# First pair's maxima in two parts, and the query sums moved to the ends of odd halves

## The edit

The first pair's rough scores are made ahead of everything only in units 0 to 5 and 8, which hold all keys of the first three query tiles (384 queries; the first half needs 288). Their maxima become rows (`first_negated_max`, `first_max_rows`, `read_first_rows`), and the exact scores of half 0 wait for these. Units 6, 7, 9 and 10 of pair 0 are done within half 0, and their rows at its end (`second_max_rows`, `read_second_rows`); half 1 waits for them. The units of pair 1 move back accordingly: half 0 has 15 banks of rough scores instead of 14, half 1 has 15 instead of 9 (both with the two of the next pair's unit 0, where they stand). From half 2 on the units stay where they were. The sums of even and odd queries of pair 1 are done after the first maxima; those of pair 3 and later move from the end of an even half to the end of the odd half before it.

```diff
-        if h % 2 == 0:
-            ahead, units = 1, {0: (1,), 2: (2,), 4: (3,), LATE: (9,), 7: (4,), END: (5,)}
-            if h == 0:
-                units[0], units[1] = (0,), (1,)
+        if h == 0:
+            units = {0: ((0, 6),), 2: ((0, 7),), 4: ((1, 0),), LATE: ((0, 9), (0, 10)), 6: ((1, 1),), 7: ((1, 2),),
+                     END: ((1, 3),)}
+        elif h == 1:
+            units = {0: ((1, 4),), 2: ((1, 5),), 3: ((1, 6),), 4: ((1, 7),), LATE: ((1, 9), (1, 10)), 6: ((1, 8),),
+                     7: ((2, 0),)}
+        elif h % 2 == 0:
+            units = {0: ((1, 1),), 2: ((1, 2),), 4: ((1, 3),), LATE: ((1, 9),), 7: ((1, 4),), END: ((1, 5),)}
         else:
-            ahead, units = (2 if at == 7 else 1), {0: (6,), 2: (7,), 4: (8,), LATE: (10,), 7: (0,)}
-        return [("S", p + ahead, u) for u in units.get(at, ())] if p + ahead < NP else []
+            units = {0: ((1, 6),), 2: ((1, 7),), 4: ((1, 8),), LATE: ((1, 10),), 7: ((2, 0),)}
+        return [("S", p + ahead, u) for ahead, u in units.get(at, ()) if p + ahead < NP]
+
+    FIRST_UNITS = (0, 1, 2, 3, 4, 5, 8)
...
-    r_items = [("S", 0, u) for u in range(NU)] + [("TR", 0)]
+    r_items = [("S", 0, u) for u in FIRST_UNITS] + [("TRA", 0)]
...
+        if h == 0:
+            r_items.append(("TRB", 0))
...
-    FIRST = 2 * (NU - 1) + 1
+    FIRST = 2 * len(FIRST_UNITS)
...
+        def first_max_rows():
+            item = ("TRA", 0)
+            for freed in r_free[item]:
+                pe.wait_ge(*freed)
+            pe.wait_ge(s_nma, 1)
+            pe.wait_ge(d_eye, 16)
+            for j in range(3):
+                ins = nc.tensor.transpose(r_bank(item)[0:65, j * P:(j + 1) * P], nm2[:, 0, j, :], ident[:, :])
+            ins.then_inc(s_TRa, 1)
+
+        def second_max_rows():
+            item = ("TRB", 0)
+            for freed in r_free[item]:
+                pe.wait_ge(*freed)
+            pe.wait_ge(s_nm, 2)
+            for j in range(2):
+                ins = nc.tensor.transpose(r_bank(item)[0:65, j * P:(j + 1) * P], nm2[:, 0, 3 + j, :], ident[:, :])
+            ins.then_inc(s_TR, 1)
...
+                    pe.wait_ge(s_trca, 1)
+                else:
+                    pe.wait_ge(s_trc, 3 * p + 3)
                 pe.wait_ge(s_qs, p + 1)
                 pe.wait_ge(d_k[p % NB], 16 * (p // NB + 1))
+            if (h, kt) == (1, 0):
+                pe.wait_ge(s_trc, 3)
...
-        for u in range(NU):
+        for u in FIRST_UNITS:
             ring_item(("S", 0, u))
-        max_rows(0)
+        first_max_rows()
...
+                    if h == 0:
+                        second_max_rows()
...
+        def read_first_rows():
+            act.wait_ge(s_TRa, 1)
+            act.wait_ge(s_zero, 3)
+            act.copy(nmT[0:65, 0, 0:3 * P], r_bank(("TRA", 0))[0:65, 0:3 * P]).then_inc(s_trca, 1)
+
+        def read_second_rows():
+            bank = r_bank(("TRB", 0))
+            act.wait_ge(s_TR, 1)
+            act.copy(nmT[0:65, 0, 3 * P:4 * P], bank[0:65, 0:P]).then_inc(s_trc, 1)
+            act.copy(nmT[0:1, 0, 4 * P:SQ], bank[0:1, P:P + 64]).then_inc(s_trc, 1)
+            act.copy(nmT[64:65, 0, 4 * P:SQ], bank[64:65, P + 64:2 * P]).then_inc(s_trc, 1)
...
-        queries_round(1)
-        last_queries_round(1)
-        read_rows_of_max(0)
+        read_first_rows()
         for h in range(NH):
             p = h // 2
             for kt in range(KT):
                 if h and kt == BLOCKS[1][0]:
                     read_sums(h - 1)
                 exps(h, kt)
+                if (h, kt) == (0, 1):
+                    queries_round(1)
+                if (h, kt) == (0, 3):
+                    last_queries_round(1)
...
+            if h == 0:
+                read_second_rows()
...
+            j = 0 if p else 3
+            dve.tensor_reduce(nm2[:, b, j:4, 0:65:64], mx[:, b, j:4, :, :], AX.X, ALU.max, negate=True).then_inc(s_nm, 1)
...
+        def first_negated_max():
+            dve.wait_ge(s_red, red_at["S", 0, FIRST_UNITS[-1]] + 2)
+            dve.wait_ge(s_zero, 3)
+            dve.tensor_reduce(nm2[:, 0, 0:3, 0:65:64], mx[:, 0, 0:3, :, :], AX.X, ALU.max, negate=True).then_inc(s_nma, 1)
+
+        def reduce_items(items):
+            for item in items:
+                reduce_item(item)
+                if item == last_unit[item[1]]:
+                    negated_max(item[1])
...
-        for u in range(3):
+        for u in FIRST_UNITS:
             reduce_item(("S", 0, u))
+        first_negated_max()
         queries(1)
-        for u in range(3, NU):
-            reduce_item(("S", 0, u))
-        negated_max(0)
         for h in range(NH):
             p = h // 2
             if h >= 2:
                 normalize(h - 2)
             for kt in range(KT):
                 if kt == BLOCKS[1][0]:
-                    for item in s_items(h, LATE):
-                        reduce_item(item)
-                    if rows_at(h):
-                        negated_max(p + 1)
+                    reduce_items(s_items(h, LATE))
                     if h:
                         reciprocals(h - 1, 0)
-                for item in s_items(h, kt):
-                    reduce_item(item)
+                reduce_items(s_items(h, kt))
                 if h and kt == 7:
                     reciprocals(h - 1, 1)
                 if h == NH - 2 and kt == 1:
...
                     weights_lo((2, 4, 8).index(kt))
                 if h == NH - 1 and kt in (2, 4):
                     weights_lo(3 + (2, 4).index(kt))
-            for item in s_items(h, END):
-                reduce_item(item)
-            if h % 2 == 0 and p + 2 < NP:
-                queries(p + 2)
+            reduce_items(s_items(h, END))
+            if h == 0:
+                queries(2)
+            if h % 2 and p + 3 < NP:
+                queries(p + 3)
         normalize(NH - 2)
         weights_lo(W_EARLY - 1)
```

More of the change, by code:

```diff
@@ L158, in soft_moe_kernel @@
     s_qs, s_khr, s_qhr, s_bdq = sems("s_qs s_khr s_qhr s_bdq")
-    s_sum, s_last = sems("s_sum s_last")
+    s_sum, s_last, s_nma, s_TRa, s_trca = sems("s_sum s_last s_nma s_TRa s_trca")
     s_Sa, s_Sb, s_Sf, s_red, s_rec, s_nm, s_TR, s_trc = sems("s_Sa s_Sb s_Sf s_red s_rec s_nm s_TR s_trc")
@@ L216, in soft_moe_kernel @@
         r_items += s_items(h, END)
+        if h == 0:
+            r_items.append(("TRB", 0))
         if rows_at(h):
             r_items.append(("TR", h // 2 + 1))
+    last_unit = {item[1]: item for item in r_items if item[0] == "S"}
     t_at = {item: n for n, item in enumerate(t_items)}
     def banks_of(item):
-        return 1 if item[0] == "SUM" or item[0] == "S" and item[2] == NU - 1 else 2
-    FIRST = 2 * (NU - 1) + 1
+        return 1 if item[0] in ("SUM", "TRA", "TRB") or item[0] == "S" and item[2] == NU - 1 else 2
+    FIRST = 2 * len(FIRST_UNITS)
     FIRST_BANKS = (0, 1, 2, 3, 4, 5)
@@ L239, in soft_moe_kernel @@
                 freed_by[bank] = (s_sum, item[1] + 1)
-            elif item[0] == "TR":
+            elif item[0] == "TRA":
+                freed_by[bank] = (s_trca, 1)
+            elif item[0] in ("TR", "TRB"):
                 freed_by[bank] = (s_trc, 3 * item[1] + 3)
@@ L484, in max_rows @@
             pe.wait_ge(s_nm, 2 * p + 2)
-            if p == 0:
-                pe.wait_ge(d_eye, 16)
             lo, hi = r_bank(item, 0), r_bank(item, 1)
@@ L500, in scores @@
                     pe.wait_ge(s_sel, 2)
-                pe.wait_ge(s_trc, 3 * p + 3)
+                    pe.wait_ge(s_trca, 1)
+                else:
+                    pe.wait_ge(s_trc, 3 * p + 3)
                 pe.wait_ge(s_qs, p + 1)
                 pe.wait_ge(d_k[p % NB], 16 * (p // NB + 1))
+            if (h, kt) == (1, 0):
+                pe.wait_ge(s_trc, 3)
             lo, hi = (psum[:, k, 0:HALF] for k in t_slot(item))
@@ L980, in negated_max @@
                 dve.wait_ge(s_zero, 3)
-            dve.tensor_reduce(nm2[:, b, 0:4, 0:65:64], mx[:, b, 0:4, :, :], AX.X, ALU.max, negate=True).then_inc(s_nm, 1)
+            j = 0 if p else 3
+            dve.tensor_reduce(nm2[:, b, j:4, 0:65:64], mx[:, b, j:4, :, :], AX.X, ALU.max, negate=True).then_inc(s_nm, 1)
             dve.tensor_reduce(nm2[:, b, 4, 0:65:64], mx[:, b, 4, 0, :].unsqueeze(1).broadcast_to([P, 2, 3]), AX.X, ALU.max,
                               negate=True).then_inc(s_nm, 1)
+        def first_negated_max():
[7 more added lines that the diff above has]
+                    negated_max(item[1])
         def reciprocals(h, part):
```

## What the kernel has to compute

```python
B, H, S, D = q.shape                     # 4, 8, 1152, 64
q_pool = q.reshape(B, H, S // 2, 2, D).mean(axis=3)
scores = scale * np.matmul(q_pool, k.transpose(0, 1, 3, 2))
scores = scores - np.max(scores, axis=-1, keepdims=True)
attn = np.exp(scores)
attn = attn / (np.sum(attn, axis=-1, keepdims=True) + 1e-09)
x = np.matmul(attn, v)                   # 2304 tokens x 512 after merging heads
...
h = x @ w_in                             # then ELU, then @ w_out
...
                                         # soft mixture of 8 experts over the tokens
```

## Where the time went without the edit

| | |
|---|---|
| time, median of 3 runs | 983.91 us (982.5 to 984.06) |
| profiled execution | 982.52 us, span 980.6 us |
| PE busy, share of the span | 934.4 us, 95% |
| DVE / ACT / POOL busy | 539.3 (55%) / 410.0 (42%) / 362.3 us (37%) |
| PE busy in 0-10, 10-20, 20-28 us | 2.06, 6.18, 4.54 us |
| PE busy in 200-300 us | 97.58 of 100 us |
| DVE busy in 200-300 us | 68.65 of 100 us |
| granted TensorE clock in these stretches | 1.00 |
| chain that ended last | PE 82%, DVE 11%, issue 3% |

### Its profile

One profiled execution on the slowest core, in us unless ns is written; L12 is line 12 of the kernel. 1 busy time (PEld: TensorE's weight loads), 2 busy tenths in 40 slices (PEclk: granted clock), 3 DMA queues, 4 the chain that ended last, 5 costly groups with the idle time before them and its releaser, 6 DMA issues.

```text
span 980.6 us, 18804 instructions
## 1 busy us (share of the span) xinstructions
PE 934.4 (95%) x7322; PEld 718.6 (73%) x7322; DVE 539.3 (55%) x1026; ACT 410.0 (42%) x817; POOL 362.3 (37%) x263
## 2 busy tenths in 40 slices
PE   3999999999999999998999999999999999999795
PEld 2665566665656555655999999999999999999432
DVE  6767666676767666756564444444434444443333
ACT  2655555555555555547443332332323332332202
POOL 1788877878788878788000000000000000000000
PEclk9999999999999999999999999999999999999898
DMA  6022112222122122203410000010000000058995
GB/s 228 28 72 73 44 55 74 74 74 72 51 73 71 28 73 74 90 1 108 130 44 2 1 2 1 17 72 1 1 1 2 1 2 1 1 199 296 374 405 208
DMA packets 36135, 76.45 MB, mean 78 GB/s; under 512 B 2896, under 2 KB 11216, under 8 KB 36048
## 3 DMA queue, kind: packets, MB, share of 16 engines
q1 hardware_dynamic: 36048, 75.26, 22.1%
HBM read 70.53 MB, written 4.72 MB: 77 GB/s over the span
## 4 chain that ended last, share of the span: by engine, by line
PE 82%; DVE 11%; issue 3%; POOL 1%; DMA 1%; ACT 1%; POOLq 0%; ACTq 0%; DVEq 0%
PE psum L523 12%; PE psum L509 9%; PE psum L590 8%; PE psum L572 7%; PE psum L573 7%; PE psum L574 7%; PE psum L592 7%; PE psum L591 7%; DVE mx L962 5%; PE psum L507 4%; PE psum L475 3%; DVE mx L969 2%; PE psum L667 2%; DVE rinv L988 2%; PE psum L435 2%
## 5 line engine op out<-in xcount | busy, mean ns | idle before, releaser
L1237 POOL TENSOR_TENSOR acc<-acc,pt 128x576 f32<-128x576 f32 x220 | 312.9, 1422 | 63.5 <-ACT pt L789 38.4
L789 ACT ACTIVATE pt<-psum 128x576 f32<-128x576 f32 x288 | 183.0, 651 | 134.8 <-PE psum L510 134.8
L509 PE MATMUL psum<-qs,kraw 64*128 64x288 f32 x576 | 183.0, 404 | 0.0
L510 PE MATMUL psum<-qs,kraw 64*128 64x288 f32 x576 | 182.9, 403 | 0.0
L962 DVE TENSOR_REDUCE mx<-psum 128x1 f32<-128x512 f32 x256 | 162.1, 677 | 18.6 <-PE psum L475 17.8
L590 PE MATMUL psum<-gh,W 128*128 128x288 f32 x512 | 157.8, 308 | 0.0
L523 PE MATMUL psum<-pt,vs 128*64 128x288 f32 x1152 | 153.6, 411 | 0.0
L573 PE MATMUL psum<-xl,W 128*128 128x288 f32 x512 | 151.0, 295 | 0.0
L592 PE MATMUL psum<-gh,W 128*128 128x288 f32 x512 | 151.0, 295 | 0.0
L572 PE MATMUL psum<-xh,W 128*128 128x288 f32 x512 | 151.0, 295 | 0.0
L574 PE MATMUL psum<-xh,W 128*128 128x288 f32 x512 | 150.7, 294 | 0.0
(11 more groups left out here) (128 smaller groups left out, 1447.5 us busy)
## 6 DMA issues: line engine op xcount, KB each, us to landing
ring<-in_w SPq DMA_DIRECT2D x32, 1024.0 KB, 8.1
qraw<-in_qT SPq DMA_DIRECT2D x16, 576.0 KB, 4.8
kraw<-in_kT SPq DMA_DIRECT2D x16, 576.0 KB, 3.7
vs<-in_v SPq DMA_DIRECT2D x16, 576.0 KB, 3.9
out<-ob SPq DMA_DIRECT2D x9, 512.0 KB, 5.0
wst<-in_w_in SPq DMA_DIRECT2D x16, 256.0 KB, 2.7
wst<-in_w_out SPq DMA_DIRECT2D x16, 256.0 KB, 3.0
sel<-in_selection SPq DMA_DIRECT2D x1, 96.0 KB, 7.1
```

Source lines behind the costliest of these rows:

```text
L509: mm(lo, kraw[0:64, p % NB, keys], qs[0:64, p % NB, q], start=False, stop=True).then_inc(s_Ta, 1)
L510: mm(hi, kraw[64:P, p % NB, keys], qs[64:P, p % NB, q], start=False, stop=True).then_inc(s_Tb, 1)
L789: act.activation(pt[:, i % NPT, :, :], t_pair(("T", h, kt))[:, :, 0:HALF], ACT.Exp, scale=SCALE)\
L1237: pool.tensor_tensor(a, first, pt[:, i % NPT, :, :], ALU.add).then_inc(s_acc, 1)
```

## Timing with the edit

The edit saved 1.0% of the run time.

| | before | after |
|---|---|---|
| time, median | 983.98 us (982.5 to 985.15, 4 runs) | 973.97 us (973.03 to 974.95, 4 runs) |
| profiled execution's span | 980.6 us | 972.0 us |
| PE busy in 200-300 us | 97.58 us | 99.78 us |
| chain that ended last, PE / DVE | 82% / 11% | 93% / 3% |

The ratio is 0.9899, with a 95% interval of 0.9882 to 0.9916: 10.0 us faster, against 10.5 us predicted (973.4 us).

A forecast was written before the change was run, and what follows sets the result against it. At the start TensorE waits for VectorE; from half 1 on TensorE sets the pace, apart from one short wait in each pair. 983.9 - 4.3 (start) - 6.2 (steady part) = 973.4 us, range 969 to 979.5 us.

The forecast's parts named there:

- the steady part: Once in a pair TensorE's 0.6 us wait for the ring, caused by the sum of queries, goes away: 6.2 us.
- the start: Before half 1, where TensorE waits for VectorE: exact scores start 6 us earlier, of which 4.3 us are kept.
- Its size: Steady pairs: 0.45 us counted for each wait removed, in about 14 pairs, 6.2 us.
- The part that goes to waits for exponentials: Steady pairs: part of each 0.6 us wait would have been held by exponentials anyway, so 0.45 us counted.
- The start of the exact scores: Half 0: first exact scores near 19.2 us instead of 25.32 us, about 5 us from VectorE and 1 us more.
- What is given back: Start, halves 0 and 1: moved matmuls about 1 us, second rows about 1 us, ring waits; 4.3 us kept.
- The 1 us forecast for waiting on the second rows: Half 1 waits for the second rows of maxima, giving back about 1 us.
- The rival: Half 1's doubled load stalls TensorE, steady waits return as waits for exponentials: 986 us; slower by over 0.2% given 0.04.

## Looking back

### Why the prediction was right

The change took 10.0 us off (983.98 to 973.97 us, ratio 0.9899), where 10.5 us were forecast. The main cause is the moved sum of even and odd queries: with it alone in the kernel before, the time was 975.17 us, and the dense stage behind the attention started 8.47 us earlier. The split of the first pair's maxima alone gave 979.91 us and 2.26 us at the same place. The mechanism held, but that the total came out so near was luck: the steady part brought 7.98 us instead of 6.2 us and the start 1.75 us instead of 4.3 us, two errors in opposite directions. The parts are told by the start of the dense stage in one profiled execution each, since the medians do not add up (the split alone gave 4.7 us by its median, the sums alone 9.4 us, 14.1 us together).

- **The steady part.** The step was: once in a pair a rough unit of TensorE waits for the ring of PSUM banks, as VectorE does the sum (1.37 us) ahead of the reductions that free them; at the end of the odd half VectorE is idle anyway. This mechanism is shown. With the move, a pair took 27.15 us and not 27.80 us; with the sum in another idle stretch of VectorE, in the middle of even halves, it was 27.15 us as well (975.04 us); and with each sum done twice at the old place the kernel took 1019.14 us, at the new place only 976.01 us. Part of the 1019.14 us is a lower granted clock behind the longer wait; in the two pairs without it the second sum cost 1.4 us, its whole length, and at the new place 0.24 us.
- **Its size** was put at 0.45 us in 14 pairs, 6.2 us, and measured 7.98 us over 13 pairs, 0.61 us each (0.65 us with the sums moved alone). The wait of 0.6 us was read from the matmul's row. The weight load in front of the same matmul shows 1.02 us, and against the kernel after this load came 0.94 us late. The part that goes to waits for exponentials was thought too small in turn: 0.30 us of the 0.94 us and not 0.15 us of 0.6 us.
- **The start of the exact scores.** It was forecast at 19.2 us and was 18.85 us. Fewer reductions and the sum put off brought the last maximum 4.9 us forward (about 5 us forecast, where 7 banks of 0.61 us and a sum of 1.37 us would be 5.6 us); another 1.5 us came behind it (about 1 us forecast, for one copy instead of three and no rough unit ahead of the scores). This step held in size, but one detail was wrong: a rough unit still stands ahead of the scores, at 18.07 us, and costs little as ScalarE copies the rows meanwhile (18.17 to 18.64 us).
- **What is given back** was the mis-sized term. Of 6.5 us at the first scores, 4.3 us were expected to last; 1.75 us lasted at the first normalization of this trace, and 2.56 us in that of the split alone. Half 0 grew from 10.90 to 13.29 us and half 1 from 14.45 to 16.77 us. Shown parts: reducing only 64 of 512 columns in half 1's six extra banks took 0.94 us off, and the same for six banks of half 0 took 0.44 us off; two executions with the same instructions up to there, in which TensorE's exact scores ran at half rate until 24.34 and until 22.16 us, differ by 0.86 us over both halves. Some of this comes with the change: the scores start 6.5 us earlier, but the fast rate came only 4.1 us earlier (24.34 instead of 28.47 us), so more of half 0 runs at the half rate. The 1 us forecast for waiting on the second rows was not found as such: TensorE waited 1.07 us at the start of half 1, for VectorE's reductions in the ring, and the exact scores behind showed no wait of their own. With the second rows made in the middle of half 0, half 0 was 0.68 us shorter and half 1 0.60 us longer. The rest, about 2.5 us, is not measured one by one. Argued only: some 0.9 us of it would be the matmuls of the six more banks of half 1, an estimate from 0.31 us between the start of a unit's matmuls and of those behind it.
- **The rival** (half 1's load makes TensorE wait at nearly every unit and eats the gain) was partly true: TensorE did wait for VectorE in half 1, 1.07 us at its first unit, and at most of its later units too (0.17 to 0.33 us in the matmuls' rows, 0.6 to 0.75 us in those of the weight loads). But both halves together grew by 4.7 us, less than the 6.5 us gained, and of the steady waits only 0.30 us a pair returned as waits for exponentials.

That the first matmuls run at half rate, and that this ends at different times in like kernels (from 22.1 to 24.6 us in the changed kernel and its variants), was not in the prediction. The Trainium skill, page "TensorE: Matmul & The Clock Gate", section "Part 1: The HAM clock gate (the "warmup" mystery)", says that an idle array runs at half its rate and that the moment of release differs from one execution to the next; the traces agree, with 0.47 us between matmuls that are later 0.24 us apart.

### What to carry over

Ask of every operation on a helper engine which releases stand behind it in its list: 1.37 us of VectorE cost 0.65 us a pair in one place; in two others a pair took 27.15 us, with TensorE busy throughout. Read a wait of TensorE from the weight loads as well as from the matmuls (1.02 and 0.60 us here). When a start is brought forward by putting work off, count the stretches that take the work up: of 6.5 us, 1.8 to 2.6 us were left two halves later. And where parts of a change are measured alone, compare a point in the trace as well as the medians: here the medians of the parts make 14.1 us, the trace 10.7 us and the change 10.0 us.

### What the hardware showed

- With each sum done twice at the old place, TensorE waited 2.00 us once in a pair. In two pairs the granted clock stayed at 1.00 behind it, in eleven it fell for a while (0.52 over 3 us in the one shown, 0.57 to 0.67 over the 4 us behind the wait in all), which cost another 1.6 us each. So 17.8 us of added work on VectorE took 34.5 us.
- In the kernel after, the profile gives a granted clock of 1.00 from 16 to 24 us, while the exact scores' matmuls start 0.47 us apart until 23.25 us and 0.24 us apart from 24.34 us on. In the run with small matmuls in front, 16 to 20 us are reported as 0.50 and 20 to 24 us as 0.75. So a granted clock of 1.00 at the very start says little; the spacing of like matmuls does. The page named above, in the same section, calls the records of these transitions unreliable, and this trace agrees.
- With small matmuls put between the first rough units, the profile has TensorE busy in all of 8 to 20 us, at a granted clock of 0.50 to 0.54; the fast spacing came at 22.27 us, in the range of the kernels without them (22.14 to 24.56 us).
